# Modality ids loaded as 24 rows and transposed, last batch's router products as tokens x experts, first two experts of TensorE written out

## The edit

The modality ids come as 24 rows of 96 ids (a 768-byte run each) instead of 96 partitions of single 8-byte pieces, straight behind the first q and k loads; GpSimd turns them into floats, TensorE transposes them and ScalarE copies them out of PSUM, before the first batch. The loads of the router weights and of the bias move behind the first q and k loads of batch 1. The last batch's router products are formed with the tokens as the stationary side, so that they stand as tokens x experts and need no copy and no transposes back. VectorE adds six small instructions to the table: tiles and first tile by number of the active expert. TensorE reads five registers ahead of the transposes of the first gathered tile, runs the first two active experts in code of their own, with constants for their waits, and loops over the rest.

```diff
@@ sync: loads
             load_qk(0, 0)
+            sp.dma_start(mod_t, mod.bitcast(i32).rearrange("(c p t) -> c p t", p=QP, t=2)).then_inc(mod_in, 16)
             for u in range(1, 4):
                 load_qk(0, u)
                 load_v(0, u - 1)
             load_v(0, 3)
-            sp.wait_ge(wg_zero, 1)
-            sp.dma_start(wg[:, :, 0:E], w_gate.rearrange("(c p) e -> p c e", p=P)).then_inc(small_in, 16)
-            sp.dma_start(bias_t, mod_bias.rearrange("(o a) e -> o a e", o=1).broadcast_to([QP, 2, E])).then_inc(mod_in, 16)
-            sp.dma_start(mod_t, mod.bitcast(i32).rearrange("(c p t) -> p c t", p=QP, t=2), allow_slow_non_contiguous=True).then_inc(mod_in, 16)
...
             for b in range(1, B):
                 next_qk(b, 0)
+                if b == 1:
+                    sp.wait_ge(wg_zero, 1)
+                    sp.dma_start(wg[:, :, 0:E], w_gate.rearrange("(c p) e -> p c e", p=P)).then_inc(small_in, 16)
+                    sp.dma_start(bias_t, mod_bias.rearrange("(o a) e -> o a e", o=1).broadcast_to([QP, 2, E])).then_inc(bias_in, 16)
@@ gpsimd
+            pool.wait_ge(mod_in, 16)
+            nc.gpsimd.tensor_copy(mod_f, mod_t[:, :, 0]).then_inc(mod_ready, 1)
...
-                pool.wait_ge(mod_in, 32)
-                nc.gpsimd.tensor_copy(is_one, mod_t[:, :, 0]).then_inc(bias_done, 1)
+                pool.wait_ge(bias_in, 16)
@@ tensor
+            def logit_tiles(dst, chunks):
+                for c in chunks:
+                    for t in range(RT_B):
+                        last = pe.matmul(dst[0:QP, t * E:(t + 1) * E], xT[:, c, t * QP:(t + 1) * QP], wg[:, c, 0:E],
+                                         start=(c == 0 and t == 0), stop=(c == KD - 1 and t == RT_B - 1))
+                return last
...
+            pe.wait_ge(mod_ready, 1)
+            pe.transpose(bank[5][0:QP, 0:NR], mod_f, ident[0:NR, 0:NR]).then_inc(mod_tr, 1)
             pe.wait_ge(consts, CONSTS)
...
-            logit_part(bank[0], (0, 1))
+            logit_tiles(bank[0], (0, 1))
             transposed(B, -1)
             last_item(1)
             values(B, -2)
             values(B, -1)
+            pe.wait_ge(x_ev, x_base(B) + 2)
+            logit_tiles(bank[0], (2,))
             for k in range(2, len(LAST_ITEMS)):
                 last_item(k)
             pe.wait_ge(x_ev, x_base(B) + 4)
-            logit_part(bank[0], (2, 3)).then_inc(x_tr, 1)
-            pe.wait_ge(x_ev, x_base(B) + 5)
-            logits_back(bank[6]).then_inc(x_tr, 1)
+            logit_tiles(bank[0], (3,)).then_inc(x_tr, 1)
...
-            x_transposed(1)
...
-                done = pe.snap(t + 1)
+                done = t + 1 if isinstance(t, int) else pe.snap(t + 1)
...
             pe.wait_ge(route_done, 1)
-            with pe.Fori(0, E) as e:
-                tiles = pe.value_load(tbl[0:1, bass.ds(e, 1)], min_val=0, max_val=NT)
-                with pe.If(tiles > 0):
-                    first = pe.value_load(tbl[0:1, bass.ds(e + E, 1)], min_val=0, max_val=NT + E - 1)
-                    act = pe.value_load(tbl[0:1, bass.ds(e + 3 * E, 1)], min_val=0, max_val=E - 1)
-                    tile(first, act * 4)
-                    with pe.If(tiles > 1):
-                        with pe.Fori(1, tiles) as i:
-                            tile(first + i, None)
             n_tiles = pe.value_load(tbl[0:1, 4 * E:4 * E + 1], min_val=NT - 2, max_val=NT + E - 1)
+            n_act = pe.value_load(tbl[0:1, 4 * E + 1:4 * E + 2], min_val=1, max_val=E)
+            tiles0, tiles1, first1 = tiles_of(0), tiles_of(1), first_of(1)
+            x_transposed(1)
+            tile(0, 0)
+            more_tiles(0, tiles0)
+            with pe.If(tiles1 > 0):
+                tile(first1, 4)
+                more_tiles(first1, tiles1)
+            with pe.If(n_act > 2):
+                with pe.Fori(2, n_act) as a:
+                    tiles, first = tiles_of(a), first_of(a)
+                    tile(first, pe.snap(a * 4))
+                    more_tiles(first, tiles)
             pe.wait_ge(xlo_done, n_tiles + 1)
@@ scalar
+            act_e.wait_ge(mod_tr, 1)
+            nc.scalar.activation(is_one, bank[5][0:QP, 0:NR], ACT.Copy).then_inc(bias_done, 1)
             batch(0, False)
...
-            act_e.wait_ge(x_tr, x_base(B) + 5)
-            nc.scalar.activation(lT, bank[0][0:LANES * EP, 0:LW], ACT.Copy).then_inc(x_ev, 1)
@@ vector
-            dve.wait_ge(x_tr, x_base(B) + 6)
-            nc.vector.tensor_tensor(lg[:, early:NR, :].rearrange("p (l t) e -> p l t e", l=LANES), by_tile(bank[6]),
-                                    bias_of[:, early:NR, :].rearrange("p (l t) e -> p l t e", l=LANES), ALU.add).then_inc(lbias_done, 1)
+            dve.wait_ge(x_tr, x_base(B) + 5)
+            nc.vector.tensor_tensor(lg[:, early:NR, :], bank[0][0:QP, 0:RT_B * E].rearrange("p (t e) -> p t e", e=E),
+                                    bias_of[:, early:NR, :], ALU.add).then_inc(lbias_done, 1)
...
             nc.vector.tensor_copy(tbl[:, E:2 * E], first_of[0:1])
+            then(nc.vector.tensor_tensor(tf[0:1, 5, :], tf[0:1, 4, :], tf[0:1, 2, :], ALU.mult))
+            then(nc.vector.tensor_tensor(pick, count[0:1, 1:E + 1].unsqueeze(2).broadcast_to([1, E, E]),
+                                         tf[0:1, 5, :].unsqueeze(1).broadcast_to([1, E, E]), ALU.is_equal))
+            then(nc.vector.tensor_tensor(picked[:, 0], pick, tf[0:1, 1, :].unsqueeze(1).broadcast_to([1, E, E]), ALU.mult))
+            then(nc.vector.tensor_tensor(picked[:, 1], pick, first_of[0:1].unsqueeze(1).broadcast_to([1, E, E]), ALU.mult))
+            then(nc.vector.reduce_sum(by_active, picked, AX))
+            nc.vector.tensor_copy(tbl[:, 6 * E + 3:8 * E + 3].rearrange("p (k a) -> p k a", k=2), by_active)
```

More of the change, by code:

```diff
@@ L209, in build @@
         minus1 = at(R, "minus1", [P, 1], f32)
-        tbl = at(R, "tbl", [1, 6 * E + 3], i32)
+        tbl = at(R, "tbl", [1, 8 * E + 3], i32)
         who_s = [at(R, f"who_s{i}", [P, 1], i32) for i in range(2)]
@@ L250, in build @@
         ti = at(RT, "ti", [QP, 2, E], i32)
+        pick = at(RT, "pick", [1, E, E], f32)
+        picked = at(RT, "picked", [1, 2, E, E], f32)
+        by_active = at(RT, "by_active", [1, 2, E], f32)
         assert cursor[RT] <= WORK + 64 * KB
@@ L261, in build @@
         far = at(TOKENS, "far", [QP, E], f32)
-        mod_t = at(TOKENS, "mod_t", [QP, NR, 2], i32)
+        mod_t = at(TOKENS, "mod_t", [NR, QP, 2], i32)
+        mod_f = at(TOKENS, "mod_f", [NR, QP], f32)
         is_one = at(TOKENS, "is_one", [QP, NR], f32)
@@ L276, in build @@
         mod_in = sem("mod_in")
+        bias_in = sem("bias_in")
+        mod_ready = sem("mod_ready")
+        mod_tr = sem("mod_tr")
         qk_in = [sem(f"qk_in{u}") for u in range(4)]
@@ L947, in tile, with tiles_of, first_of, more_tiles @@
                 last.then_inc(y_done, 1)
-            pe.wait_ge(route_done, 1)
-            with pe.Fori(0, E) as e:
-                tiles = pe.value_load(tbl[0:1, bass.ds(e, 1)], min_val=0, max_val=NT)
-                with pe.If(tiles > 0):
-                    first = pe.value_load(tbl[0:1, bass.ds(e + E, 1)], min_val=0, max_val=NT + E - 1)
-                    act = pe.value_load(tbl[0:1, bass.ds(e + 3 * E, 1)], min_val=0, max_val=E - 1)
-                    tile(first, act * 4)
-                    with pe.If(tiles > 1):
-                        with pe.Fori(1, tiles) as i:
-                            tile(first + i, None)
-            n_tiles = pe.value_load(tbl[0:1, 4 * E:4 * E + 1], min_val=NT - 2, max_val=NT + E - 1)
+            def tiles_of(a):
+                return pe.value_load(tbl[0:1, bass.ds(a + (6 * E + 3), 1)], min_val=0, max_val=NT)
+            def first_of(a):
+                return pe.value_load(tbl[0:1, bass.ds(a + (7 * E + 3), 1)], min_val=0, max_val=NT + E - 1)
+            def more_tiles(first, tiles):
+                with pe.If(tiles > 1):
+                    with pe.Fori(1, tiles) as i:
+                        tile(first + i, None)
+            pe.wait_ge(route_done, 1)
+            n_tiles = pe.value_load(tbl[0:1, 4 * E:4 * E + 1], min_val=NT - 2, max_val=NT + E - 1)
+            n_act = pe.value_load(tbl[0:1, 4 * E + 1:4 * E + 2], min_val=1, max_val=E)
[11 more added lines that the diff above has]
+                    more_tiles(first, tiles)
             pe.wait_ge(xlo_done, n_tiles + 1)
@@ L1048, in _ @@
             last.then_inc(xtr_done, 1)
-            n_act = pe.value_load(tbl[0:1, 4 * E + 1:4 * E + 2], min_val=1, max_val=E)
             pe.wait_ge(w1_lo, n_act * 4 + 5)
```

## The program it belongs to

```python
def _attn_ref(q, k, v):
    rel = pos[:, None] - pos[None, :]
    mask_plain = (rel >= 0) & (rel < 32)
    mask_dil = (rel >= 0) & (rel < 128) & (rel % 4 == 0)     # heads 4 to 7
    scores = np.where(masks, scale * q @ k.T, -1e9)
    return softmax(scores) @ v

def _moe_ref(x, modality_id, w_gate, modality_bias, w1, w2):
    logits = x @ w_gate + modality_bias[modality_id]
    e_idx = np.argmax(logits, axis=1)
    probs = softmax(logits)
    gate_w = probs[np.arange(N), e_idx]
    for e in range(E):
        mask = e_idx == e
        h = np.maximum(x[mask] @ w1[e], 0.0)
        out[mask] = gate_w[mask, None] * (h @ w2[e])

def _moe2_ref(x, w_in, w_out):
    h = x @ w_in
    g = np.where(h >= 1, h, np.where(h <= -1, 0.0, (h + 1) ** 2 / 4.0))
    return g @ w_out
```

## Where the time went without the edit

| quantity | value |
|---|---|
| median of 3 runs | 848.82 us (848.48 to 852.32) |
| profiled execution, its time | 847.59 us |
| profiled execution, its span | 845.5 us |
| PE busy | 785.9 us (93%) |
| DVE / ACT / POOL busy | 359.1 / 321.2 / 115.5 us |
| mean granted TensorE clock | 0.968 |
| PE idle before the router's sort products, for DVE | 11.9 us |
| chain that ended last | PE 85%, DVE 5%, ACT 3%, issue 3%, DMA 2%, SPq 1% |

### One profiled run, no edit

The page is one execution under the profiler, slowest core; times in us unless marked ns, Lnnn a source line. Parts: engine busy times, 40 slices in busy tenths (PEclk is TensorE's granted clock), DMA queues, the critical chain, the costliest instruction groups (busy, mean ns, idle before and its releaser), DMA issues.

```text
span 845.5 us, 15571 instructions
## 1 busy us (share of the span) xinstructions
PE 785.9 (93%) x6019; PEld 673.8 (80%) x6020; DVE 359.1 (42%) x691; ACT 321.2 (38%) x623; POOL 115.5 (14%) x171
## 2 busy tenths in 40 slices
PE   5899981799999998998999999999999999999994
PEld 4788860588888887787888888888888888899993
DVE  4577767521222123425543434333443434353431
ACT  4466541322222224335543433333433334344331
POOL 2061480110110110140100200110011010101001
PEclk9899995799999999999999999999999999999997
DMA  9899943953222225721323422344343233100000
GB/s 175 175 235 223 237 133 128 246 138 50 38 40 46 50 45 123 174 45 31 131 100 107 172 103 100 141 165 140 110 165 142 100 128 113 41 1 37 1 1 37
DMA packets 92199, 92.31 MB, mean 109 GB/s; under 512 B 60084, under 2 KB 65972, under 8 KB 91636
## 3 DMA queue, kind: packets, MB, share of 16 engines
q1 hardware_dynamic: 81332, 71.91, 30.7%
q0 software_dynamic: 5344, 14.69, 8.4%
q10 hardware_dynamic: 5472, 4.99, 1.8%
HBM read 76.61 MB, written 14.96 MB: 108 GB/s over the span
## 4 chain that ended last, share of the span: by engine, by line
PE 85%; DVE 5%; ACT 3%; issue 3%; DMA 2%; SPq 1%; ACTq 0%; POOL 0%; DVEq 0%
PE bank L904 22%; PE bank L906 22%; PE bank L905 22%; PE bank L805 2%; PE bank L827 2%; PE bank L987 2%; PE bank L969 2%; PE bank L916 2%; PE bank L789 1%; PE bank L739 1%; PE bank L744 1%; DMA kn<-in_k 1%; PE bank L999 1%; PE bank L889 1%; SPq L398 1%
## 5 line engine op out<-in xcount | busy, mean ns | idle before, releaser
L1235 ACT ACTIVATE above<-bank,minus 128x384 f32<-128x384 f32 x96 | 55.9, 582 | 175.2 <-DVE ramp L1513 175.2
L1521 DVE TENSOR_TENSOR ramp<-ramp,above 128x384 f32<-128x384 f32 x96 | 53.6, 558 | 103.6 <-ACT ramp L1236 103.6
L1455 DVE TENSOR_TENSOR hT_l<-bank,hT_h 128x512 fp32r<-128x512 f32 x36 | 24.9, 691 | 141.9 <-ACT hT_h L1151 141.9
L1525 DVE TENSOR_TENSOR g_l<-ramp,g_h 128x384 fp32r<-128x384 f32 x96 | 53.6, 558 | 72.9 <-ACT g_h L1256 72.9
L1513 DVE TENSOR_SCALAR ramp<-bank 128x384 f32<-128x384 f32 x96 | 53.4, 556 | 66.0 <-PE bank L906 66.0
L1256 ACT ACTIVATE g_h<-ramp 128x384 fp32r<-128x384 f32 x96 | 50.4, 525 | 72.3 <-DVE ramp L1521 42.0
L904 PE MATMUL bank<-yT_a,win_h 128*128 128x384 f32 x192 | 64.7, 337 | 0.7 <-DVE yT_a L1506 0.7
L904 PE MATMUL bank<-w_h,xT_h 128*128 128x512 f32 x144 | 59.2, 411 | 6.4 <-DVE w_l L1445 3.6
L906 PE MATMUL bank<-yT_a,win_l 128*128 128x384 f32 x192 | 64.8, 337 | 0.0
L906 PE MATMUL bank<-yT_b,win_l 128*128 128x384 f32 x192 | 64.7, 337 | 0.0
L904 PE MATMUL bank<-yT_b,win_h 128*128 128x384 f32 x192 | 64.6, 337 | 0.0
(11 more groups left out here) (226 smaller groups left out, 1606.3 us busy)
## 6 DMA issues: line engine op xcount, KB each, us to landing
sw<-in_moe_w SPq DMA_DIRECT2D x64, 512.0 KB, 5.7
raw<-in_moe_w SPq DMA_DIRECT2D x16, 512.0 KB, 7.1
y_sorted<-y_sb ACTq DMA_DIRECT2D x19, 256.0 KB, 2.5
qn<-in_q SPq DMA_DIRECT2D x32, 144.0 KB, 3.8
kn<-in_k SPq DMA_DIRECT2D x32, 144.0 KB, 3.7
yraw<-y_sorted SPq DMA_DIRECT2D x6, 768.0 KB, 6.9
win_raw<-in_moe_w_in SPq DMA_DIRECT2D x4, 1024.0 KB, 6.9
vn<-in_v SPq DMA_DIRECT2D x32, 80.0 KB, 4.4
```

Of the source, the lines that this page charges most:

```text
L1235: nc.scalar.activation(above[f % 2], u_bank[f % 3][:, 0:TG], ACT.Relu, bias=minus1).then_inc(r_done, 1)
L1455: nc.vector.tensor_tensor(hT_l[:, cs, :].rearrange("p c t -> p (c t)"), bank[3 + half_][:, :], hT_h[:, cs, :].rearrange("p c t -> p (c t)" ...
L1521: nc.vector.tensor_tensor(ramp[f % 2], ramp[f % 2], above[f % 2], ALU.add).then_inc(g_done, 1)
L1525: nc.vector.tensor_tensor(g_l[f % 2], ramp[f % 2], g_h[f % 2].bitcast(f32), ALU.subtract).then_inc(gl_done, 1)
```

## Forecast, written ahead of the run

The prediction took TensorE (93% busy) to bound the kernel, so only its gaps could shrink. Terms of 2.8 + 1.3 + 1.0 = 5.1 us, 4.8 kept, gave 848.8 to 844.0 us, range 841.0 to 847.6.

## Timing with the edit

About level: a run takes 0.42% less time than it did.

The changed kernel takes 846.62 us (median of 18 executions, 842.38 to 851.21); the kernel before, run beside it, takes 850.57 us (848.48 to 854.13). The ratio is 0.9958 with a 95% interval of 0.9943 to 0.9973: 3.6 us faster, 2.3 to 4.8 us.

What follows compares the result with a forecast made beforehand.

Steps and rivals of the forecast that it cites:

- three steps: Three TensorE gaps: 2.8 us at batch 1's k, 1.3 us at the last router products, 1.0 us before the first expert product.
- Beyond that the table is read a little less at later experts; I count nothing.: Expert walk after the first expert product: slightly fewer table reads at later experts, counted as no gain.
- The premise that only gaps can shrink: Whole kernel: TensorE is 93% busy and bounds it, so only its idle gaps can shrink; the change touches three.
- The loads: Batch 1's wait for k: issue about 1.4 us earlier and a clear queue take 2.8 of 3.8 us.
- The router products: Last batch: six narrow products in 0.9 us replace 2.53 us; twelve earlier cost 0.3 us; net 1.3 us gained.
- The start of the expert stage: Gathered tile to first expert product: 2.2 us of reads and branches move ahead of the transposes; net 1.0 us gained.
- The rival that the prediction named: Five reads of nearly 1 us hold transposes back 4 us, k stays late: about 850 us; no separate chance given.
- The sum: Whole kernel: 2.8 + 1.3 + 1.0 = 5.1 us gained, of which 4.8 us were kept.
- The more likely class: Whole kernel: faster by over 0.5%, chance 0.56, against 0.37 for within and 0.07 for slower.

## Looking back

### Why the prediction was right in the sum and wrong in two of its three steps

The change makes the kernel 3.6 us faster (2.3 to 4.8 us at 850.57 us). **The main cause is that TensorE no longer walks over experts that have no tile.** With only that part of the change applied, the kernel was 4.5 us faster (ratio 0.9947, 0.993 to 0.9964). With the walk over active experts alone and no expert written out, it was 5.3 us faster (0.9938, 0.9915 to 0.9961). In the trace before, TensorE stood idle for 2.79 us between its two active experts, waiting for no other engine, and the granted clock then averaged 0.66 over the next 4 us; at the end of the stage another 2.4 us of the same kind stood ahead of the next transposes, of which 1.2 us were gained, as a wait for VectorE grew behind them. All three traces of kernels that walk over all eight experts have both gaps (2.7 to 2.8 us and 2.4 us) and the expert stage at 235.9 to 236.8 us; all five that walk over the active ones have neither, and the stage at 231.0 to 232.7 us. The walk over active experts also reads two registers per expert instead of three, and has two other reads moved from behind the last expert to the start; how much of the gain these carry and how much the empty turns is not separated.

Point by point:

- **"Beyond that the table is read a little less at later experts; I count nothing."** This is the term that failed most. It left out 4 to 5 us, the largest of all. On these inputs two experts have tiles and six have none, two of them between the active ones. By the code, TensorE's sequencer reads a register and turns the loop for each empty expert, and reads three registers for an active one. In the loop over the active experts, two reads passed beside running products without a gap; the longer walk came out as 2.79 us of idle TensorE, and the lower clock behind it raised the loss. That reads and loop turns add up in this way is argued from the code; that the gaps go when the list holds only active experts is what the runs showed. The view of TensorE's waits before had both gaps, 2.8 and 2.4 us, as "issue", and a look at them would have shown that there was something to price. The premise that only gaps can shrink missed the clock in the same way: the products behind a gap ran at the lower level.
- **The loads: I took 2.8 us of a 3.8 us wait for k at batch 1.** The direction held. With the loads changed alone the kernel was 1.7 us faster (0.3 to 3.1 us), less than forecast, but the interval holds the 2.8 us. The wait at batch 1 went, and 3.13 us of waiting for k stood at batch 2; in the changed kernel 3.30 us did. SyncE issues batch 1's first q at 23.62 us instead of 24.94 us, 1.3 us earlier, about the 1.4 us that the prediction had; that the rest of the wait belongs to the pace of the loads and moved on is my reading, and one trace each does not show it, since two of the four traces with the old loads also have no wait at batch 1 and 3.1 and 4.4 us at batch 2. How much each execution waits is not settled: the waits for k added up to 4.7 us before, and to 3.1, 4.4 and 6.2 us in the other three traces with the old loads; with the new ones they were 4.0, 3.3, 4.7 and 0 us. From the start to the first transposes of the last unit's tokens the four traces with the old loads took 120.07 to 124.81 us and the four with the new ones 118.55 to 119.72 us, so the loads may give more than 1.7 us, and the trace that the forecast was read from was the quickest of the old ones there.
- **The router products: I forecast 1.3 us gained, and they cost time.** Applied alone they made the kernel 1.7 us slower (ratio 1.002, 1.0001 to 1.004); with only them taken back out of the whole change it was 5.8 us faster than before, not 3.6. I set six narrow products at 0.9 us against 2.53 us for the last products, their copy and the transposes back. The six took 1.19 us at the full clock (2.4 GHz) and 2.09 us at the lower level (1.2 GHz), and the 2.53 us stood at the lower level: at the full clock, in the kernel with only the walk changed, the old way took 1.69 us. Like against like, from the last products' start to the bias add, it is 2.12 against 2.53 us and 1.22 against 1.69 us, 0.4 to 0.5 us saved and not 1.6. I took twelve in place of six wide ones for 0.3 us more; they took 2.13 us where the wide ones took 0.85 us, 1.3 us more, and this lies ahead of the transposes that the last heads wait for. Six more narrow products, those of the third of the four chunks that a router product sums over, were not in my sum at all. At the full clock their 1.19 us fit into TensorE's 1.36 us wait for `xo_d`, of which 0.25 us were left; at the lower clock they took 2.09 us and no wait was left to hide them. A product with 96 stationary columns and 8 streamed is recorded as two instructions of 89 ns (2.13 us / 24) at the full clock, while the old form with 32 columns and 192 streamed takes 71 ns (0.85 us / 12), with half as many instructions per chunk. The Trainium skill, "TensorE: Matmul & The Clock Gate", section "LDWEIGHTS (loading the stationary operand)", has the weight load go by the number of columns, about P / 1.2 ns; for 96 columns that is an estimate of 80 ns per load. By that rule the 96 stationary columns set the time and not the 8 streamed ones, and the trace comes near it, with 89 ns each at the full clock.
- **The start of the expert stage: I forecast 1.0 us gained, and 0.4 us was lost.** From the sorted token list to the first expert product it took 8.57 to 8.75 us in the three traces with the old walk and 9.11 to 9.20 us in the three with five reads ahead of the transposes. The reads and branches that followed the split of the first tile did go: the product now follows the tile's low part at once, 1.41 us of idle time for it. But the table is finished at about 152.4 us and the transposes start at 156.00 us, so the five reads took about 3.6 us, 0.7 us each, where the prediction had 2.3 us, taken from ScalarE's 2.48 us for four reads and their branches. That measure was wrong twice. By the code ScalarE makes five reads there, as expert 0 has no tile: one for it and four for expert 1. And the 2.48 us are counted from the end of ScalarE's running instruction; from its start at 151.31 us to the next one at 154.84 us it is 3.53 us, which would be 0.7 us for each of five reads, as on TensorE. That the reads ran beside that instruction is my inference from this agreement. With the transposes put ahead of the reads, the first product stood 7.51 us behind the token list in place of 9.11 us. The rival that the prediction named had this mechanism, reads that hold back the transposes; here it delayed them by 2.5 us (6.59 us behind the list in place of 4.06), and the missed gain at the empty experts outweighed it.
- **The sum.** 4.8 us forecast, 3.6 us measured. The 846.62 us lie inside the stated 841.0 to 847.6 us, though 18 executions put the kernel before at 850.57 us and not at the 848.82 us that I started from. The more likely class, faster by over half a per cent, did not come: it was 0.42% (0.27 to 0.57%). The sum came near by luck: an overlooked 4 to 5 us stood against some 5.5 us of terms taken too well, 1.1 us at the loads (2.8 against 1.7), 3.0 us at the router products (1.3 gained against 1.7 lost), 1.4 us at the start (1.0 gained against 0.4 lost). The parts applied alone add up to 4.5 + 1.7 - 1.7 = 4.5 us, and the whole has 3.6 us, within the intervals.

The Trainium skill, "Runtime: NRT & Kernel Launch", section "Instruction fetch mechanics", has a taken branch outside the fetched pages force a fetch before the engine goes on, and draws from it that full unrolling is preferred. If such a fetch made the gap between the experts, the traffic of an instruction queue would show beside it. No run bears that out: the loop over active experts had no gap, as the written-out code had none, and the DMA queues of the trace before hold no instruction fetch from 318 to 332 us, nor around the second gap, from 332 to 398 us. From 318 to 332 us:

```profile
q0 software_dynamic: 80, 0.26, 14.6%
q10 hardware_dynamic: 400, 0.49, 11.6%
q1 hardware_dynamic: 127, 0.23, 4.3%
```

What stays open: how much of the router products' cost is their length and how much is the clock. The times here run from the first transposes of the last unit's tokens to the bias add. In two of the three kernels with narrow products the granted clock fell to half during or right behind the first block of them (13.45 and 11.47 us); in the third it stayed full (8.99 us). With the wide ones it fell only at the last products or just ahead of them in three kernels (9.21 to 9.54 us) and not at all in two (8.38 us). One trace each does not tell whether the narrow products bring the fall about. At the full clock alone they cost 0.6 us there (8.99 against 8.38 us).

### What to carry to other kernels

Look at an engine's waits for "issue" by themselves: here the idle stretches that no other engine released went when a loop with bounds from data stopped visiting experts without work. Compact the list, so that the loop visits only what has work; writing the body out gained nothing that these runs can tell and put three more reads ahead of the start. Price a register read from the time its inputs are ready to the next instruction, keep reads behind the work they would delay, and do not price a matmul by its streamed columns alone: 8 streamed with 96 stationary took longer per instruction (89 ns) than 192 streamed with 32 stationary (71 ns). Before comparing a price with a stretch of a trace, look at the clock in that stretch. A wait for a load stream may stand elsewhere once it is gone from one place; one trace does not tell, so look at several.

### What the runs showed that I had not expected

- A register read from SBUF on TensorE costs about 0.7 us: five took 3.6 us from the finished table to the transposes, and with the transposes first the first expert product came 3.63 us behind their start, with the same five reads between.
- One gap of 2.79 us on TensorE was followed by 4 us with a mean granted clock of 0.66: six products recorded at 0.63 to 0.79 us each, where later ones have 0.39 us. From one tile's transposes to the next it took 16.73 us there (322.43 to 339.16 us), where a tile elsewhere has 12.28 us.
- A product with 8 streamed columns and 96 stationary ones takes 174 ns per recorded instruction at the lower clock (2.09 us / 12) and 99 ns at the full one (1.19 us / 12; 89 ns in the longer block of 24), so its time goes with the clock although it streams almost nothing.
